# Residual products of the MLP weights moved from VectorE to GpSimd, and the input projection moved to earlier panels

**Profile.** One profiled execution on the slowest core, in us unless ns is written; L12 is line 12 of the kernel. 1 busy time (PEld: TensorE's weight loads), 2 busy tenths in 40 slices (PEclk: granted clock), 3 DMA queues, 4 the chain that ended last, 5 costly groups with the idle time before them and its releaser, 6 DMA issues.

```text
span 475.4 us, 8542 instructions
## 1 busy us (share of the span) xinstructions
PE 466.1 (98%) x3176; PEld 417.4 (88%) x3176; DVE 318.2 (67%) x697; ACT 233.0 (49%) x540; POOL 53.7 (11%) x56
## 2 busy tenths in 40 slices
PE   7999998999999999999999999999999999999997
PEld 4788887989999999888888998888888889999997
DVE  4788978888789988764765977765633684611630
ACT  1666745555667655643474555643333732222112
POOL 2278960000000000000100000001000050000000
PEclk9999999999999999999999999999999999999999
DMA  8999801362222342211220432220115200011003
GB/s 270 413 314 305 280 1 45 135 221 88 90 89 90 128 138 91 90 50 38 90 90 10 135 123 90 90 70 21 44 29 209 84 0 1 1 68 66 1 0 134
DMA packets 19929, 50.31 MB, mean 106 GB/s; under 512 B 1456, under 2 KB 3120, under 8 KB 18608
## 3 DMA queue, kind: packets, MB, share of 16 engines
q1 hardware_dynamic: 19472, 49.24, 29.9%
q10 hardware_dynamic: 416, 0.53, 0.4%
HBM read 46.61 MB, written 3.15 MB: 105 GB/s over the span
## 4 chain that ended last, share of the span: by engine, by line
PE 93%; DVE 2%; DMA 2%; ACT 1%; issue 1%; SPq 0%; DVEq 0%
PE bank L1265 11%; PE bank L1177 9%; PE bank L1175 9%; PE bank L1178 9%; PE bank L1158 8%; PE bank L1156 8%; PE bank L1159 8%; PE bank L1280 7%; PE bank L1217 2%; PE bank L1216 2%; PE bank L1215 2%; PE bank L1025 2%; PE bank L1070 2%; PE bank L1064 2%; DMA att<-attn 1%; PE bank L1210 1%
## 5 line engine op out<-in xcount | busy, mean ns | idle before, releaser
L1156 PE MATMUL bank<-bh,w1c 128*128 128x256 f32 x336 | 94.7, 282 | 2.2 <-DVE c L830 0.8
L1159 PE MATMUL bank<-bh,w1c 128*128 128x256 f32 x336 | 94.7, 282 | 0.0
L1158 PE MATMUL bank<-bl,w1c 128*128 128x256 f32 x336 | 94.6, 282 | 0.0
L1177 PE MATMUL bank<-hl,w2h 128*128 128x512 f32 x192 | 75.9, 396 | 0.0
L1175 PE MATMUL bank<-hh,w2h 128*128 128x512 f32 x192 | 75.8, 395 | 0.0
L1178 PE MATMUL bank<-hh,w2l 128*128 128x512 f32 x192 | 74.7, 389 | 0.0
L1156 PEld LDWEIGHTS bank<-bh,w1c 128*128 128x128 f32 x336 | 63.5, 189 | 9.2 <-DVE w1c L797 2.8
L1158 PEld LDWEIGHTS bank<-bl,w1c 128*128 128x128 f32 x336 | 63.4, 189 | 5.5
L830 DVE TENSOR_TENSOR c<-bank,p 128x256 f32<-128x256 f32 x72 | 30.5, 424 | 52.1 <-PE bank L1159 31.0
L1159 PEld LDWEIGHTS bank<-bh,w1c 128*128 128x128 f32 x336 | 63.4, 189 | 0.0
L549 ACT ACTIVATE p<-bank 128x256 f32<-128x256 f32 x72 | 27.5, 381 | 47.0 <-PE bank L1159 46.0
(11 more groups left out here) (120 smaller groups left out, 904.4 us busy)
## 6 DMA issues: line engine op xcount, KB each, us to landing
w1raw<-w SPq DMA_DIRECT2D x24, 512.0 KB, 5.0
w2raw<-w SPq DMA_DIRECT2D x24, 512.0 KB, 4.0
att<-attn SPq DMA_DIRECT2D x7, 1152.0 KB, 7.2
att<-attn SPq DMA_DIRECT2D x10, 384.0 KB, 5.3
out_T<-stage SPq DMA_DIRECT2D x7, 384.0 KB, 2.3
wsp_raw<-w_sp SPq DMA_DIRECT2D x1, 2304.0 KB, 8.2
winraw<-w_in SPq DMA_DIRECT2D x1, 2048.0 KB, 9.4
tab<-decay SPq DMA_DIRECT2D x7, 258.0 KB, 4.2
```

What stands on the lines that cost most here:

```text
L1156: mm(o, w1c[k][:, 0, q, s], bh[:, q, c, :], start=(opens and c == 0), stop=False, skip_group_check=True)
L1158: mm(o, w1c[k][:, 0, q, s], bl[:, q, c, :], start=False, stop=False, skip_group_check=True)
L1159: m = mm(o, w1c[k][:, 1, q, s], bh[:, q, c, :], start=False, stop=(c == 1), skip_group_check=True)
L1177: mm(ch_ps[c][:, :], w2h[h][:, s], hl[k][:, h, :], start=False, stop=False, skip_group_check=True)
```

**Timings so far.**

| | us |
|---|---|
| median of 3 runs | 477.27 (477.08 to 478.92) |
| profiled execution | 477.27, span 475.4 |
| TensorE busy | 466.1 (98%), granted clock 1.0 |
| VectorE busy | 318.2 (67%) |
| ScalarE busy | 233.0 (49%) |
| GpSimd busy | 53.7 (11%) |
| VectorE, rests of w2 (L802) | 46 of 0.68 |
| load of the spatial weights | issued 354.2, landed 8.2 later |
| ScalarE begins to round them | 368.45 |

**Task.**

```python
x = retention(q, k, v)                       # state = gamma*state + k v^T ; y = scale * q state
u = x + (x.T @ U @ V).T                      # rank 32 over the tokens
x2 = u + np.maximum(u @ w_ch1, 0.0) @ w_ch2  # the 24 panels
h = np.maximum(x2 @ w_in, 0.0)               # "in" groups
a, v = h[..., :512], h[..., 512:]
v_n = (v - mean(v)) / np.sqrt(var(v) + 1e-06)
v_s = np.einsum('ts,bsd->btd', w_spatial, v_n) + b_spatial[None, :, None]
return (a * v_s) @ w_out
```

**Patch.** The rests of w2 (two per panel) and the token sums of blocks 1 and 2 go from VectorE's program into GpSimd's. Their separate semaphore for panel 0 is gone. The input projection of block t-1 and everything that belongs to it (rounding, rests, statistics, normalisation) moves from panels j = 4 to 7 to panels j = 1 to 4. The last three token rests are made in one go at the end of the block's last panel, and the low-rank output `up(NI - 1)` is issued before product (0, 6) instead of after product (1, 0).

```diff
@@ sync
-                if n == 2:
-                    sp.wait_ge(w2_first_lo, 2)
-                else:
-                    sp.wait_ge(w2_lo, 2 * (n - 2))
+                sp.wait_ge(w2_lo, 2 * (n - 1))
                 load_w2(n)
@@ gpsimd
+            def token_sum(t, s):
+                a, b = (...)[s]
+                if s == 0:
+                    pool.wait_ge(u_done, 2 * NI if t else 2 * PAIRS)
+                    if t:
+                        pool.wait_ge(b_lo, NQ * t)
+                if s == 1 or s == 3:
+                    pool.wait_ge(t_sum, 4 * t + (s + 1) // 2)
+                nc.gpsimd.tensor_tensor(tsum(t)[:, s, :, :], a, b, ALU.subtract).then_inc(t_sum, 1)
+            def rest_w2(n, h):
+                pool.wait_ge(w2_hi, 2 * n + h + 1)
+                nc.gpsimd.tensor_tensor(w2l[h][:, :], w2raw[n % 2][:, h, :], raw(w2h[h])[:, :],
+                                        ALU.subtract).then_inc(w2_lo, 1)
-            for t in range(NT - 1):
-                rstds(t)
+            for t in range(NT):
+                for j in range(NP):
+                    n = t * NP + j
+                    if n > 1:
+                        rest_w2(n - 1, 1)
+                    if n:
+                        rest_w2(n, 0)
+                    if t and j == 2:
+                        rstds(t - 1)
+                    if t < NT - 1 and 3 <= j <= 6:
+                        token_sum(t + 1, j - 3)
+            rest_w2(NN - 1, 1)
@@ scalar
-                    if t and j == 4:
+                    if t and j == 1:
                         round_x2(t - 1, range(0, 2))
...
-                    if t and j >= 4:
-                        relu_in(t - 1, range(2 * j - 8, 2 * j - 6))
+                    if t and 1 <= j <= 4:
+                        relu_in(t - 1, range(2 * j - 2, 2 * j))
@@ vector
-                    if t and j == 0:
-                        rest_b(t, range(5, NQ))
-                    if n > 1:
-                        rest_w2(n - 1, 1)
...
-                    else:
-                        rest_w2(n, 0)
                     rest_hid(n, 2)
                     if final:
-                        rest_b(t + 1, range(2, 5))
-                    elif t < NT - 1 and 1 <= j <= 2:
-                        token_sums(t + 1, range(2 * j - 2, 2 * j))
-                    if t and j == 4:
+                        rest_b(t + 1, range(2, NQ))
+                    if t and j == 1:
                         rest_x2(t - 1)
-                    if t and 4 <= j <= 5:
-                        statistics(t - 1, range(2 * j - 8, 2 * j - 6))
-                    if t and j == 6:
+                    if t and 1 <= j <= 2:
+                        statistics(t - 1, range(2 * j - 2, 2 * j))
+                    if t and j == 3:
                         normalise(t - 1)
@@ tensor
             product(0, 5)
+            up(NI - 1)
             product(0, 6)
...
                     product(n, 0)
-                    if n == 1:
-                        up(NI - 1)
                     for q in range(1, 7):
                         product(n, q)
                         ch2(n - 1, q - 1)
                     ch2(n - 1, 6)
                     ch2(n - 1, 7)
-                    if t and j == 4:
+                    if t and j == 1:
                         in_first(t - 1)
-                    elif t and j > 4:
-                        in_group(t - 1, 2 * j - 8)
-                        in_group(t - 1, 2 * j - 7)
+                    elif t and 2 <= j <= 4:
+                        in_group(t - 1, 2 * j - 2)
+                        in_group(t - 1, 2 * j - 1)
```

More of the change, by code:

```diff
@@ L215, in retention_mlp_spatial_gating_kernel @@
         w2_lo = sem("w2_lo")
-        w2_first_lo = sem("w2_first_lo")
         pr_done = sem("pr_done")
@@ L412, in first_weight_rest @@
                                             ALU.subtract).then_inc(w1_lo, 1)
[L414 to L424, removed]
+            def token_sum(t, s):
+                a, b = ((u_block(t, 0, 1), u_block(t, 0, 0)), (u_block(t, 1, 1), tsum(t)[:, 0, :, :]),
+                        (u_block(t, 1, 1), u_block(t, 0, 1)), (u_block(t, 1, 0), tsum(t)[:, 1, :, :]))[s]
+                if s == 0:
[5 more added lines that the diff above has]
+                nc.gpsimd.tensor_tensor(tsum(t)[:, s, :, :], a, b, ALU.subtract).then_inc(t_sum, 1)
             def first_token_rest(qs):
@@ L456, in _ @@
                     first_weight_rest(range(4, NQ))
-                    first_rests_w2()
+                    rest_w2(0, 0)
+                    rest_w2(0, 1)
                 elif i == 5:
-                    first_token_sums()
+                    for q in range(4):
+                        token_sum(0, q)
                 elif i == 6:
@@ L672, in round_v @@
                     act.wait_ge(vn_done, CT * (NT - 1))
-                    act.wait_ge(w2_lo, 2 * NN - 2)
+                    act.wait_ge(w2_lo, 2 * NN)
                 if m == CT:
@@ L798, in rest_w1 @@
                                             ALU.subtract).then_inc(w1_lo, 1)
[L800 to L814, removed]
             def rest_b(t, qs):
@@ L964, in _ @@
                         rest_win(j - 3)
-            rest_w2(NN - 1, 1)
             add_x2(NT - 1, range(CT))
@@ L1166, in ch2 @@
                     pe.wait_ge(hid_lo, 3 * n + 2 + h)
[L1167 to L1170, removed]
+                    pe.wait_ge(w2_lo, 2 * n + h + 1)
                 if j == 0 and n and h == 0:
```

**Predicted.** TensorE was taken as the bound, busy at full clock from 95 us, so only waits could change. 477.3 + 0.2 (end) + 0.1 (boundaries) - 0.1 (start) = 477.5 us, range 476.5 to 479.2.

**Outcome.** The kernel now needs 0.67% more time.

The changed kernel takes 481.59 us in the median of 7 runs, against 478.74 us in the median of 7 for the kernel before, taken in the same comparison. The ratio is 1.0067, with a 95% interval of 1.0048 to 1.0086, which is some 3.2 us more (0.0067 of 478). The time lies above the predicted range.

A forecast was written before the change was run, and what follows sets the result against it.

The forecast's parts named there:

- The size of VectorE's delay at the block boundaries: Two block boundaries: seven token rests before VectorE's next sum instead of five, up to 0.7 us later each, 0.1 us counted.
- the w2 rest that left VectorE: Block boundaries: one w2 rest of 0.68 us subtracted from the two added token rests, leaving up to 0.7 us delay.
- Two engines' times taken as independent: Moved w2 rests: 0.68 us each leaves VectorE, 1.3 to 1.6 us each on GpSimd, with no mutual slowing counted.
- The slower side: Late rests stall TensorE at boundaries, early projection starts and last panel: 2.9 us in all, 480.2 us; slower chance 0.09.
- The early output of the low-rank step: Panel 0, before the seventh product: 0.6 us of matmuls fill a 0.8 us gap but leave another wait; about 0 won.
- The last panel: GpSimd finishes the first w2 half at about 356.1 us, at worst 356.5; TensorE wants it at 356.1: 0 to 0.4 lost.
- The later load of the spatial weights: Issued 5.4 us later, at 359.6, landing at about 368 before ScalarE comes at 368.45: nothing lost.
- The early input projection: Its groups no longer stand between in the last panel; the slower case allowed 0.5 us at each early start.

**Why the prediction was wrong.**

The forecast was no change, 477.5 us with 476.5 to 479.2 us; it came out 0.67% slower.

- **The size of VectorE's delay at the block boundaries: wrong, and this is the main cause of the outcome.** The prediction counted "up to 0.7 us later each" from the longer run of token rests and 0.1 us of it as a wait. Measured were 2.97 us later at the first boundary, and TensorE waits of 1.62 and 1.53 us at the two, 3.15 us in all. GpSimd's subtraction of w2 now runs at the same time as VectorE's token rests (the subtractions that make the `lo` parts of the tokens, both operands in SBUF), and they take longer beside it: 1.78 us for a rest that takes 0.68, 2.48 us for three that take 1.89. This adds 1.7 us to the 1.2 us of the two rests now standing ahead of the sum, against 1.33 us of room. The 0.7 us that the prediction took off for the w2 rest that left VectorE did not come either: the first token rest began 0.05 us after the panel's start instead of 0.01 us ahead of it, mainly since VectorE was 0.47 us late in the panel before, behind two rests of w_in that took 2.95 us beside GpSimd's work instead of 1.28. With only the four w2 rests at the boundaries back on VectorE the changed kernel took 478.57 us, ratio 1.0002 to the kernel before. With only the last two token rests back behind the sum it took 478.49 us, ratio 1.0005. The changed order alone, on the kernel before, took 477.77 us, ratio 1.0001. Neither part costs anything measurable alone; together they exceed the room.
- **Two engines' times taken as independent: the failed step behind it.** Each operation was priced by the duration of the one engine (1.3 to 1.6 us for a w2 rest on GpSimd, 0.68 us for a rest on VectorE), as if the other engine were silent. The trace before had a sign of it: GpSimd's two subtractions of w2 there took 1274 and 1867 ns for the same shape, and the longer one began at 43.02 us while VectorE worked on a product of two SBUF operands (42.69 to 43.75 us). The Trainium skill, page "SBUF — State Buffer", section "Who interferes with whom", states that a VectorE instruction with two SBUF inputs contends with a GpSimd instruction that reads SBUF. The same page of the Trainium skill, section "SBUF: two separate sides", says that whichever of the two starts first has the shared ports for its whole instruction. This case's trace agrees: the token rest that usually takes 0.68 us was taken up at 154.44 us, while a GpSimd subtraction ran from 153.89 to 155.68 us, and ended at 156.22 us.
- **The slower side was named with its place, too low in its size.** The prediction's strongest counter-case had 0.7 us at each boundary plus 0.5 us at each early start of the projection and 0.5 us in the last panel, 480.2 us. That its total is close to the measured 481.6 us is an accident: the boundaries alone took 3.15 us, the other places nothing.
- **The early output of the low-rank step wins nothing: right.** TensorE's wait of 0.85 us that it fills became 0.49 us, and the wait of 0.71 us that it left behind became 1.07 us: 1.56 us before and after.
- **The last panel: right, at the low end.** GpSimd was done with the first half of w2 at 367.49 us and TensorE's group that wants it began at 367.66 us, at its own pace; 0 to 0.4 us had been allowed, 0.2 us of it in the sum.
- **The later load of the spatial weights: right for TensorE.** It was issued at 365.79 us and landed 8.2 us later, 0.8 us before ScalarE came to it. ScalarE still waited 0.29 us, for the load of the bias that is issued right behind it and that it waits for together with the weights (issued 366.16 us, 8.9 us to landing). TensorE did not wait.
- **The early input projection: right for itself, with an omission.** It starts without a wait, but it takes its groups from the end of the panel ahead of the second boundary, where they gave VectorE 5.4 us. With the projection late again the kernel took 479.46 us: the second wait was gone, the first (1.60 us) not.

**What to carry to other kernels.**

Work moved from VectorE to an idle GpSimd was hardly taken off VectorE here, where both read their operands from SBUF: 37 us of moved work (46 rests of 0.68 us and eight token sums of 0.69 us) made VectorE's busy time only 1.3 us shorter. What counts is whether a moved operation falls beside a chain of VectorE with little room, so look for the place where VectorE is last in time for TensorE and keep GpSimd silent there. Changes that each fit into the same 1.3 us of room do not fit together, so add up all that is put ahead of one wanted result.

**What the runs showed of the hardware.**

VectorE operations with two SBUF operands became longer beside GpSimd, those with one operand in PSUM did not (the sums `c<-bank,p`: 424 ns in the mean before, 422 after). The groups of VectorE in the changed kernel:

```profile
L795 DVE TENSOR_TENSOR wsum<-w1raw 128x256 f32<-128x256 f32 x46 | 34.6, 752 | 1.6 <-DMA w1raw<-w 1.6
...
L866 DVE TENSOR_TENSOR winl<-winraw,winh 128x512 fp32r<-128x512 f32 x8 | 11.8, 1513 | 0.4
```

The first has a mean of 418 ns in the kernel before, and single ones take up to 1444 ns now; the second has 683 ns in the kernel before, and 684 ns in the changed kernel with all w2 rests of panels 1 to 23 back on VectorE. In one stretch of the changed kernel GpSimd subtracts from 162.93 to 164.37 us, and VectorE's additions from PSUM (`bank`) beside it take the usual time, 2.47 us for four, as in the kernel before (2.48 us):

```profile
163.15 0.43 DVE L828 SCALAR_TENSOR_TENSOR hl<-bank,hh 128x256 fp32r<-128x256 f32 x1
163.49 2.47 DVE L838 TENSOR_TENSOR u<-bank,u 128x512 f32<-128x512 f32 x4
...
166.41 1.44 DVE L795 TENSOR_TENSOR wsum<-w1raw 128x256 f32<-128x256 f32 x1
```

The weight sum at 166.41 us, both operands in SBUF, met GpSimd's next subtraction (166.27 to 167.57 us) and took 1.44 us. GpSimd's operations become longer too: its subtraction at 153.89 us, which found VectorE at work on a token rest, took 1.79 us instead of 1.29. Two SBUF operands are not the only case: the normalisation, a VectorE operation with one tensor operand in SBUF and fp32 on both sides, took 1042 ns in the mean instead of 864, and 863 ns with the w2 rests of panels 1 to 23 back on VectorE.
